# A chunked linear-attention kernel whose products into y are made in four quarters of 32 output rows

## The chip, the core and the metric

The kernel runs on one core of a Trainium2 chip. The metric is the device time of one execution in microseconds; the times given are the median, lowest and highest of three runs.

## The reference

Three stages follow each other, all in float32. The first is a recurrence over 768 steps for 4 batches and 8 heads of 48 dimensions; the change touches only this stage:

```python
for t in range(S):
    cur = einsum('bhd,bhe->bhde', u[None] * kt, vt)
    y[:, :, t] = einsum('bhd,bhde->bhe', rt, state + cur)
    state = wt[:, :, :, None] * state + einsum('bhd,bhe->bhde', kt, vt)
x = y as (3072 tokens, 384)
x = (sigmoid(x @ w_gate) * (x @ w_val)) @ w_out       # 384 -> 1536 -> 384
out = (maximum(x @ w_in, 0) ** 2) @ w_out2            # 384 -> 2048 -> 384
```

## The kernel before

**Tiling.** The 768 steps are cut into NC = 6 chunks of C = 128 steps, the 8 heads into G = 4 pairs. A *unit* n = c * G + g is one chunk and one pair of heads for all B = 4 batches; there are 24. HD = 96 is the width of a pair, D = 48 that of a head.

**One unit.** VectorE makes the decayed forms of r and k in blocks of four steps (`work_in_blocks`). TensorE transposes them (`transpose_block`, L609, and `tb`, L703, L724, L791); ScalarE copies them out as `rd` and `kd`, and sets parts aside as `rz` (L932) and `ks` (L937, L939, L964), while VectorE multiplies the decay into them level by level (`next_level`, L1253 to L1261). From `ks` and `rz` TensorE makes the attention weights of levels 2 to 6 (`pair_level`, called by `pair_levels`): levels 6, 5 and 4 with L617, whose outputs are 64, 32 and 16 rows each, and levels 3 and 2 with L623, in four quarters of 32 rows and 32 columns. ScalarE (`take_far`, L974) and VectorE (`near_weights`, L1285 and L1290) put them into `att`. Then `attend` (L674 to L686) makes y of the unit in a bank of PSUM: for each of 4 batches the product of `rd` with `state` (L683), 96 rows deep and 96 columns wide, and onto it, for each of two heads, the product of `att` with `vn` (L685), 128 rows deep and 48 columns wide. It waits for `near`, `far_ready` and `vn_in`, and its last matmul raises `y_done`; ScalarE's `take_y` (L988) copies y out. `key_value` (L691) makes the product that VectorE adds to the state (`decay_state`, L1298, `next_state`, L1307).

**Order.** Each engine's program is written by hand. In the first chunk (`first_chunk`) TensorE has nothing but the attention, and fills its waits with matmuls whose result nobody reads (`stay_awake`, L645). From the second chunk on (`chunk`), the attention of chunk c runs between the gated projection of chunk c - 1: a unit has nine slots, in each of which TensorE first does one step of the projection (`up` twice, `down` once, each of nine matmuls of 512 columns, L749 to L751) and then its part of the attention: transposes in slots 0 and 1, `key_value` of the unit before in slot 1, `pair_levels` in slot 5, `transpose_keys` (L671) in slot 6 and `attend` in slot 8. VectorE and ScalarE have the same slots. In the second chunk they also split the weights into high and low parts (`weights_lo`, L1388, and `split_weights`, L907). Behind the last unit of a chunk `transpose_rest` brings y to the form of the projection (L730, L734). Behind the last chunk stand the projections of the last chunk and the whole second pair of projections, with no attention in them; that part begins at about 650 us.

What `attend` writes and reads, in the code's own words:

```python
y = psum[:, bank, b * HD:(b + 1) * HD]
mm(y, rd_of(n)[:, b, :], state[:, g, b, :], start=True, stop=False, skip_group_check=True)
```

In `mm` the second argument is stationary, the third is moving.

Of the kernel before, what the change touches and what calls it, by code (L numbers as in the profile page):

```python
# [44 lines left out]
def at_least(eng, sem, value):  # L45

    if isinstance(value, int) and value <= 0:
        return
    eng.wait_ge(sem, value)


def build_program(nc, r, k, v, w, u, moe_w_gate, moe_w_val, moe_w_out, moe2_w_in, moe2_w_out, out):
    B, H, S, D = r.shape
# [6 lines left out]
    HD = 2 * D  # L60
# [26 lines left out]
    with ctx:  # L87
# [51 lines left out]
        vn = at.put("vn", [P, 2, B, HD])  # L139
# [18 lines left out]
        att = at.put("att", [P, B, 2, C])  # L158
# [3 lines left out]
        state = at.put("state", [HD, G, B, HD])  # L162
        near_mask = at.put("near_mask", [P, 2, 16])

        def in_first_chunk(n):
            return isinstance(n, int) and n < G
# [5 lines left out]
        def rd_of(n):  # L172
            return rd_early if in_first_chunk(n) and n % 2 == 1 else rd_usual
# [23 lines left out]
        psum = ctx.enter_context(nc.psum_tensor("psum", [P, 8, PSUM_COLS], F32))  # L197
# [403 lines left out]
        def _(pe):  # L601
            mm = nc.tensor.matmul
# [71 lines left out]
            def attend(n, c, g, bank=MISC):  # L674
                if bank == Y_EARLY:
                    at_least(pe, y_ready, n)
                pe.wait_ge(vn_in[g % 2], 32 * (2 * c + g // 2 + 1))

                pe.wait_ge(near.sem, near.after(n, 12))
                pe.wait_ge(far_ready, n + 1)  # L680
                for b in range(B):
                    y = psum[:, bank, b * HD:(b + 1) * HD]
                    mm(y, rd_of(n)[:, b, :], state[:, g, b, :], start=True, stop=False, skip_group_check=True)  # L683
                    for h in range(2):
                        last = mm(y[:, h * D:(h + 1) * D], att[:, b, h, :], vn[:, g % 2, b, h * D:(h + 1) * D],  # L685
                                  start=False, stop=True, skip_group_check=True)  # L686
                last.then_inc(y_done, 1)

            def key_value(n, parity, bank=MISC):
# [5 lines left out]
            def attention(c, g, slot):  # L695
                n = c * G + g
                if slot == 1 and g == 0:
                    pe.wait_ge(xlo_ready, c * KC)
                if slot == 0 and g > 0:

                    transpose_block(rf, tr_rf, TR, [(blk.sem, blk_after(n, "rF3")), (kh_ready, n)])
                    at_least(pe, y_ready, n)
                    nc.tensor.transpose(psum[0:HD, MISC, TB_COLS], tb[:, :, :], ident[:, :]).then_inc(tr_tb, 1)  # L703
                elif slot == 1:

                    transpose_block(kg, tr_kg, TR, [(blk.sem, blk_after(n, "kG0")), (td_ready, n + 1)])

                    key_value(n - 1, (g - 1) % 2)
                elif slot == 5:
                    pair_levels(n)  # L710
                elif slot == 6:
                    transpose_keys(n)
                elif slot == 8:
                    if g == G - 1:
                        pe.wait_ge(kh_ready, n + 1)
                        pe.wait_ge(ysm.sem, ysm.after(n, 7))
                        pe.wait_ge(y_ready, n)
                        transpose_x(c, 0)
                    attend(n, c, g)
# [75 lines left out]
            def first_chunk():  # L795
                transpose_early(0)
                for n in range(G):
                    pair_levels_early(n)
                    transpose_keys(n)
                    at_least(pe, y_ready, n)  # L800
                    if n + 1 < G:
                        stay_awake(Y_EARLY, 13)
                    else:


                        pe.wait_ge(ysm.sem, ysm.after(n - 1, 7))
                        transpose_x(0, 0)
                        transpose_x(0, 1)
                        stay_awake(Y_EARLY, 5)
                    attend(n, 0, n, Y_EARLY)  # L810
                    if n + 1 < G:
                        at_least(pe, sup.sem, sup.after(n - 1, 3))
                        pe.wait_ge(td_ready, n + 2)
                        pe.wait_ge(kh_ready, n + 1)
                        key_value(n, n % 2, KV_EARLY)
                pe.wait_ge(ysm.sem, ysm.after(G - 1, 7))
                pe.wait_ge(y_ready, G)
                pe.wait_ge(sup.sem, sup.after(G - 2, 3))
                transpose_x(0, 2)
                transpose_next(G, MISC)  # L820
# [680 lines left out]
```

## Time and profile before

| | |
|---|---|
| median of three runs | 1142.77 us (1141.04 to 1143.35) |
| the profiled execution's own time | 1142.19 us |
| its span | 1140.5 us |
| TensorE, matmuls | busy 1094.3 us, 96% of the span, 8248 records |
| TensorE, weight loads | busy 952.2 us, 83% |
| VectorE | busy 670.6 us, 59% |
| ScalarE | busy 501.0 us, 44% |
| mean granted clock of TensorE | 0.986 |

The span runs from the first to the last instruction on the core. PE is TensorE's matmuls, PEld its weight loads, DVE VectorE, ACT ScalarE, POOL GpSimd, SPq the queue of transfers that SyncE issues. L683 is line 683 of the kernel. A matmul's record is longer than the step from it to the next one, as matmuls are pipelined; what a group takes is read from starts. An f32 matmul leaves two pairs of records, each a weight load and a matmul. In a form, 96*128 96x96 is 96 rows and 128 stationary columns, with a moving operand of 96 rows and 96 columns.

### The profile page before, as it was taken

What the parts mean: (1) busy time and instruction counts of PE and PEld (TensorE: products, weight loads), DVE (VectorE), ACT (ScalarE), POOL (GpSimd) and SP (SyncE); (2) the same over time, 40 slices, a digit from 0 to 9 for tenths busy, and PEclk for the clock granted to TensorE, in tenths of its full rate; (3) what the DMA queues carried; (4) which work ended last, traced back from release to release, by engine and by line L of the source; (5) the groups of instructions that cost most, each with busy time, mean ns of one, the idle gap of its engine ahead of it and who ended that gap; (6) DMA issues with size and microseconds to landing.
All of it is one profiled execution on the core that took longest, in us unless ns stands there. A gap on an engine that the chain in (4) does not pass through costs nothing.

```text
span 1140.5 us, 21816 instructions
## 1 busy us (share of the span) xinstructions
PE 1094.3 (96%) x8248; PEld 952.2 (83%) x8248; DVE 670.6 (59%) x1726; ACT 501.0 (44%) x1055; POOL 22.9 (2%) x54
## 2 busy tenths in 40 slices
PE   4898999999999999999999999999999999999996
PEld 3887778888878887888888888899999999999995
DVE  5876897777767776776875544433333334333332
ACT  3653665555555545444545534433333333233322
POOL 3310000000000000000000000000000000000000
PEclk9978999999999999999999999999999999999999
DMA  4521111211111111111210070100102010020100
GB/s 154 181 83 35 36 36 36 64 36 40 43 55 43 42 48 52 46 46 37 64 36 15 4 270 5 56 1 1 56 1 56 1 56 1 1 55 0 28 0 28
DMA packets 63573, 52.68 MB, mean 46 GB/s; under 512 B 27120, under 2 KB 55920, under 8 KB 63472
## 3 DMA queue, kind: packets, MB, share of 16 engines
q1 hardware_dynamic: 63472, 51.32, 14.8%
q8 instruction: 64, 1.05, 0.4%
q14 instruction: 37, 0.30, 0.1%
HBM read 41.88 MB, written 9.44 MB: 45 GB/s over the span
## 4 chain that ended last, share of the span: by engine, by line
PE 87%; DVE 5%; ACT 3%; issue 2%; SPq 1%; DMA 1%; DVEq 0%; ACTq 0%
PE psum L749 24%; PE psum L751 23%; PE psum L750 23%; PE psum L617 4%; PE psum L685 3%; PE psum L683 2%; PE psum L609 2%; PE psum L623 1%; ACT rz L932 1%; PE psum L691 1%; SPq L439 1%; PE psum L645 1%; DVE att L1285 1%; PE psum L671 1%; DVE rd L1253 1%
## 5 line engine op out<-in xcount | busy, mean ns | idle before, releaser
L907 ACT CAST g_hi<-g_full 128x512 fp32r<-128x512 f32 x168 | 104.3, 621 | 211.6 <-DVE g_full L1400 134.7
L749 PE MATMUL psum<-x_hi,w_hi 128*128 128x512 f32 x432 | 176.7, 409 | 2.2 <-issue 1.6
L1450 DVE SCALAR_TENSOR_TENSOR g_full<-psum,g_full 128x512 f32<-128x512 f32 x96 | 66.6, 693 | 184.3 <-ACT g_full L1138 184.3
L751 PE MATMUL psum<-x_hi,w_lo 128*128 128x512 f32 x432 | 169.9, 393 | 0.0
L750 PE MATMUL psum<-x_lo,w_hi 128*128 128x512 f32 x432 | 169.4, 392 | 0.0
L1388 DVE TENSOR_TENSOR g_lo<-g_full,g_hi 128x512 fp32r<-128x512 f32 x168 | 115.8, 689 | 89.3 <-ACT g_hi L907 89.3
L1138 ACT ACTIVATE g_full<-psum 128x512 f32<-128x512 f32 x96 | 57.5, 599 | 194.3 <-PE psum L751 194.3
L749 PE MATMUL psum<-w_hi,g_hi 128*128 128x384 f32 x384 | 129.4, 337 | 0.7 <-DVE g_lo L1388 0.7
L751 PE MATMUL psum<-w_hi,g_lo 128*128 128x384 f32 x384 | 129.5, 337 | 0.0
L750 PE MATMUL psum<-w_lo,g_hi 128*128 128x384 f32 x384 | 129.0, 336 | 0.0
L932 ACT ACTIVATE rz<-rd,head_mask 96x256 f32<-96x256 f32 x220 | 99.9, 502 | 19.9 <-DVE rd L1253 19.7
L749 PEld LDWEIGHTS psum<-x_hi,w_hi 128*128 128x128 f32 x432 | 81.6, 189 | 18.9 <-issue 2.4
L751 PEld LDWEIGHTS psum<-x_hi,w_lo 128*128 128x128 f32 x432 | 81.5, 189 | 18.0
L750 PEld LDWEIGHTS psum<-x_lo,w_hi 128*128 128x128 f32 x432 | 81.8, 189 | 14.8
L749 PE MATMUL psum<-g_hi,w_hi 128*128 128x512 f32 x216 | 86.0, 398 | 0.0
L751 PE MATMUL psum<-g_hi,w_lo 128*128 128x512 f32 x216 | 84.4, 391 | 0.0
L750 PE MATMUL psum<-g_lo,w_hi 128*128 128x512 f32 x216 | 84.2, 390 | 0.0
L1400 DVE TENSOR_TENSOR g_full<-g_full,psum 128x512 f32<-128x512 f32 x72 | 49.2, 683 | 51.2 <-PE psum L751 50.6
L749 PEld LDWEIGHTS psum<-w_hi,g_hi 128*128 128x128 f32 x384 | 72.2, 188 | 5.3 <-DVE g_lo L1388 1.0
L750 PEld LDWEIGHTS psum<-w_lo,g_hi 128*128 128x128 f32 x384 | 72.1, 188 | 4.1
L751 PEld LDWEIGHTS psum<-w_hi,g_lo 128*128 128x128 f32 x384 | 72.0, 188 | 0.0
L1253 DVE TENSOR_TENSOR rd<-rd,total 96x256 f32<-96x256 f32 x110 | 46.0, 418 | 42.7 <-ACT rz L932 41.2
(140 smaller groups left out, 1939.7 us busy)
## 6 DMA issues: line engine op xcount, KB each, us to landing
w_raw<-in_moe_w_out SPq DMA_DIRECT2D x7, 768.0 KB, 7.3
vt<-in_v SPq DMA_DIRECT2D x48, 96.0 KB
vn<-in_v SPq DMA_DIRECT2D x48, 96.0 KB, 4.2
x_scratch<-x_out SPq DMA_DIRECT2D x18, 256.0 KB, 2.3
x_in<-x_scratch SPq DMA_DIRECT2D x6, 768.0 KB, 4.3
out_y<-o_sb SPq DMA_DIRECT2D x24, 192.0 KB
rt<-in_r SPq DMA_DIRECT2D x44, 96.0 KB
kt<-in_k SPq DMA_DIRECT2D x44, 96.0 KB
```

The costliest lines, as they stand in the source:

```text
L617: last = mm(psum[far_rows(l, i), FAR, far_cols(l, i, b, b + 1)], ks[l][:, b, h * i:h * (i + 1)], rz[l][:, b, :, h * i:h * (i + 1)], start= ...
L685: last = mm(y[:, h * D:(h + 1) * D], att[:, b, h, :], vn[:, g % 2, b, h * D:(h + 1) * D], start=False, stop=True, skip_group_check=True)
L749: mm(o, a_hi, b_hi, start=first, stop=False, skip_group_check=True)
L750: mm(o, a_hi, b_lo, start=False, stop=False, skip_group_check=True)
L751: return mm(o, a_lo, b_hi, start=False, stop=last, skip_group_check=True)
L907: return nc.scalar.copy(hi, src).then_inc(ready, 1)
L932: last = nc.scalar.activation(dst, src, ACT.Copy, scale=head_mask[:, head:head + 1])
L1138: nc.scalar.activation(g_full[:, f % 2, :], psum[:, h_bank(f), :], ACT.Relu).then_inc(relu_ready, 1)
L1253: tt(rv, rv, along(t[:, :, 0], [HD, x, h], 2), MUL).then_inc(lev_r.sem, 1)
L1388: return tt(lo, src, hi.bitcast(F32), SUB).then_inc(ready, 1)
L1400: tt(g_full[:, f % 2, :], g_full[:, f % 2, :], psum[:, VAL, :], MUL).then_inc(g_ready, 1)
L1450: nc.vector.scalar_tensor_tensor(g_full[:, f % 2, :], psum[:, h_bank(f), :], 0.0, g_full[:, f % 2, :], op0=ALU.max, op1=MUL).then_inc(q_re ...
```

## The change

`attend` makes each of its products in four matmuls, one for each quarter of 32 output rows. Each takes the 32 columns of `rd` or `att` that belong to these rows as stationary, and the same moving operand as before. The order is: four quarters of L683's product, then four of the first head, four of the second, then the next batch. So 12 matmuls a unit become 48. Waits, semaphores, banks, sums and all other lines stay; lines behind it move down by five (L683 becomes L684, L685 becomes L689).

```diff
--- before.py
+++ after.py
@@ -679,11 +679,16 @@
                 pe.wait_ge(near.sem, near.after(n, 12))
                 pe.wait_ge(far_ready, n + 1)
                 for b in range(B):
-                    y = psum[:, bank, b * HD:(b + 1) * HD]
-                    mm(y, rd_of(n)[:, b, :], state[:, g, b, :], start=True, stop=False, skip_group_check=True)
+                    for q in range(4):
+                        rows = slice(32 * q, 32 * q + 32)
+                        mm(psum[rows, bank, b * HD:(b + 1) * HD], rd_of(n)[:, b, rows], state[:, g, b, :],
+                           start=True, stop=False, skip_group_check=True)
                     for h in range(2):
-                        last = mm(y[:, h * D:(h + 1) * D], att[:, b, h, :], vn[:, g % 2, b, h * D:(h + 1) * D],
-                                  start=False, stop=True, skip_group_check=True)
+                        for q in range(4):
+                            rows = slice(32 * q, 32 * q + 32)
+                            last = mm(psum[rows, bank, b * HD + h * D:b * HD + (h + 1) * D], att[:, b, h, rows],
+                                      vn[:, g % 2, b, h * D:(h + 1) * D],
+                                      start=False, stop=True, skip_group_check=True)
                 last.then_inc(y_done, 1)
 
             def key_value(n, parity, bank=MISC):
```

## Rows read from the trace of the kernel before

**Rows 1.** The page: span, busy time of each engine, the chain that ended last.
```profile
span 1140.5 us, 21816 instructions
...
PE 1094.3 (96%) x8248; PEld 952.2 (83%) x8248; DVE 670.6 (59%) x1726; ACT 501.0 (44%) x1055; POOL 22.9 (2%) x54
...
PE 87%; DVE 5%; ACT 3%; issue 2%; SPq 1%; DMA 1%; DVEq 0%; ACTq 0%
```

**Rows 2.** Waits of TensorE, 107 to 660 us: who for whom, us, times, longest.
```profile
PE psum L617 <- ACT ks L939: 9.0, 7, 1.6
PE psum L749 <- issue: 1.6, 2, 0.9
```

**Rows 3.** Groups by form: rows*stationary columns, moving, count, busy us, mean ns.
```profile
L685 PE MATMUL psum<-vn,att 128*128 128x48 f32 x384 | 56.7, 271 | 0.0
...
L623 PE MATMUL psum<-rz,ks 96*32 96x32 f32 x1536 | 20.1, 204 | 1.6 <-ACT ks L964 1.6
...
L617 PE MATMUL psum<-rz,ks 96*16 96x32 f32 x768 | 16.3, 198 | 9.0 <-ACT ks L939 9.0
...
L617 PE MATMUL psum<-rz,ks 96*32 96x64 f32 x384 | 15.4, 224 | 0.0
```

**Rows 4.** Timeline of TensorE, one attend: start us, us, what.
```profile
127.01 0.39 PE L751 MATMUL psum<-g_hi,w_lo 128*128 128x512 f32 x1
127.24 0.36 PE L683 MATMUL psum<-state,rd 96*128 96x96 f32 x2
127.44 0.57 PE L685 MATMUL psum<-vn,att 128*128 128x48 f32 x4
...
129.84 0.48 PE L749 MATMUL psum<-x_hi,w_hi 128*128 128x512 f32 x1
130.16 0.40 PE L750 MATMUL psum<-x_lo,w_hi 128*128 128x512 f32 x1
```

**Rows 5.** Timeline of TensorE, one slot 5.
```profile
255.12 0.39 PE L751 MATMUL psum<-g_hi,w_lo 128*128 128x512 f32 x1
255.44 2.11 PE L617 MATMUL psum<-rz,ks 96*16 96x32 f32 x56
257.48 0.76 PE L623 MATMUL psum<-rz,ks 96*32 96x32 f32 x64
258.18 0.50 PE L749 MATMUL psum<-x_hi,w_hi 128*128 128x512 f32 x1
258.51 0.40 PE L750 MATMUL psum<-x_lo,w_hi 128*128 128x512 f32 x1
```

**Rows 6.** Timeline of TensorE in the first chunk, levels 4 and 5.
```profile
43.31 0.65 PE L617 MATMUL psum<-rz,ks 96*16 96x32 f32 x32
...
44.98 0.64 PE L617 MATMUL psum<-rz,ks 96*32 96x64 f32 x16
```

**Rows 7.** The chain that ended last, 36 to 120 us: start us, us, what.
```profile
54.67 0.43 PE psum L683 x2
...
70.32 0.49 PE psum L671 x4
...
95.23 1.16 DVE a_blk L1220
...
99.30 6.30 DMA wt<-in_w
```

**Rows 8.** Timeline of VectorE, four places; in brackets its wait and who ended it.
```profile
71.79 2.58 DVE L1285 COPY_PREDICATED att<-near_mask,psum 32x128 f32<-32x128 int32 x8 [4.35 <-ACT att L974]
...
137.24 0.42 DVE L1253 TENSOR_TENSOR rd<-rd,total 96x256 f32<-96x256 f32 x1 [0.58 <-ACT rz L932]
...
164.94 0.42 DVE L1253 TENSOR_TENSOR rd<-rd,total 96x256 f32<-96x256 f32 x1 [0.48 <-ACT rz L932]
...
272.50 0.69 DVE L1400 TENSOR_TENSOR g_full<-g_full,psum 128x512 f32<-128x512 f32 x1 [2.65 <-PE psum L751]
```

**Rows 9.** Windows of the first chunk: busy us (records), granted clock, DMA share.
```profile
56.50:66.70 10.20, 10.20 (x134) 0.50 0.64 204
```

## The prediction

> **What bounds the kernel now.** I read the page first. TensorE is busy for 1094.3 of 1140.5 us and carries 87% of the chain that ended last [rows 1]; what TensorE does less of is worth time, if nothing else then ends later. Next its waits between 107 and 660 us, the chunks in which the products into y stand: 7 waits of 9.0 us in total, for the last `ks` of a unit, and nothing else of weight [rows 2]. So in these chunks TensorE runs from one instruction to the next, but for one place in slot 5.
>
> Then the forms, by shape [rows 3]. 192 products are L685, 384 records: each f32 matmul is a weight load and a stream, twice. The products of the near levels (L623) have the form that the change gives to `attend`: 96 rows, 32 stationary columns, each quarter of the output rows in turn. So the trace has the new form already, with 32 moving columns where `attend` has 96 and 48.
>
> Last, one `attend` between two up and down projections [rows 4]. The last matmul ahead starts at 127.01, the first pair of L683 at 127.24, the next up projection at 129.84, its second matmul at 130.16. 24 pairs of load and stream take 2.60 us, 0.108 us a pair, and they do so for 48 moving columns as for 96: what sets the pace is the 128 stationary columns that each pair loads, not what it streams.
>
> **The new attend.** 12 matmuls become 48, 24 pairs become 96; the columns that are loaded stay the same in all (a quarter each), while every quarter streams all of the moving columns again. What this costs depends on how far the four quarters run side by side.
>
> *Side by side.* In slot 5, 64 pairs of L623 take 0.76 us [rows 5]; less one duration of 0.204 [rows 3], that is 0.556 us for 63 steps, 8.8 ns a step. With two quarters in turn, 32 pairs of 32 moving columns take 0.65 us and 16 pairs of 64 columns 0.64 us, both at full clock [rows 6]; less 0.198 and 0.224 [rows 3], 14.6 and 27.7 ns a step. Per quarter (two steps) this is 29.2 and 55.5 ns: 0.82 ns a moving column and 2.9 ns on top, with both quarters at it at once. Four quarters take 4 x 8.8 = 35 ns for 32 columns. I take the difference from 29 to be the load of 32 stationary columns (a quarter of 0.108 us is 27 ns, and 16 in the form with two quarters), which longer streams cover. Then a pair costs its quarter 82 ns with 96 columns and 42 ns with 48, and one batch 2 x 82 + 4 x 42 = 332 ns; four batches 1.33 us. If instead all four were slowed as 35 to 29, it would be 1.60 us; that end stays in the range. The other end, 96 steps of 8.8 ns or 0.84 us, I leave out, since the two-quarter rows show a quarter streaming for every one of its columns.
>
> *Going in and out.* From the last full matmul to the first of the narrow form: 255.12 to 255.44, 0.32 us, where it was 0.23 into L683 [rows 4, 5]. The first load is not covered: 0.03. The last quarter starts some 0.02 behind the first. Behind L623 the next up projection comes 0.70 us after its first pair, 0.55 of it steps and 0.03 the last stream: 0.12 us to empty; then 258.18 to 258.51, 0.33, to the second matmul, against 0.32 now. Sum: 0.32 + 0.03 + 1.33 + 0.02 + 0.12 + 0.33 = 2.15 us, where 127.01 to 130.16 is 3.15 us now. **An attend gives back 1.00 us**, 0.73 at the bad end. The Trainium skill (TensorEngine Tiling (Array Packing), Key Properties) says that a change of tiling mode drains TensorE; the 0.32 and the 0.12 us are this trace's price for it, and without a drain the gain would be some 0.2 us more.
>
> **What lets it through.** 24 attends, one a unit. In the chunks from 107 us on there are 20. Behind an attend the next units of VectorE's work are not tied to it, so TensorE moves 1 us nearer to them. In a usual unit VectorE waits 2.65 us for TensorE there (272.50) [rows 8]: enough for 1.00. In the chunk that also splits weights it has no such wait in two units; it waits for ScalarE's `rz`, which follows TensorE's transposes, 0.58 and 0.48 us (137.24, 164.94). Those two units give 0.58 and 0.48, then VectorE is late. The waits in slot 5 stay as they are: their chain starts from transposes behind the attend. Steady part: 18 x 1.00 + 0.58 + 0.48 = 19.1 us.
>
> In the first chunk TensorE is not always the last. Behind the attend of unit 1 the chain stays on TensorE from 54.67 to 70.32 [rows 7], and VectorE waits 4.35 us before L1285 [rows 8]: that attend counts. Unit 2 looks the same; I count it too. Unit 0's is followed by a chain on VectorE, and unit 3's lies beside a load that VectorE starts (95.23) and that lands at 105.6: both nothing. TensorE has half its clock (0.50, so 1.2 GHz) from 56.5 to 66.7 [rows 9], and each such stretch costs 5.1 us of TensorE's work; I let these stretches stand, so 2 x 1.0 = 2.0 us. Bounds: 0, if the longer idle times move one of them over the chain, and 5, if the two attends leave theirs.
>
> **Sum.** 19.1 + 2.0 = 21.1 us off the profiled execution's own 1142.2 us (its span is 1140.5): **1121.1 us**. The median of the runs shown is 1142.8, 0.6 above it, so that no correction is made. No DMA, semaphore or evacuation changes; ScalarE's `take_y` comes as far behind the attend as now.
>
> **Rivals.**
> *Two at a time.* The rows show four quarters side by side for 32 moving columns alone; with 64, never more than two. If long streams run two at a time, streaming takes 2 x 1.33 = 2.66 us and an attend 3.48, 0.33 more than now: 20 x 0.33 is +6.6, **1148.8 us**, slower. It decides from 2.33 us of streaming on, 1.75 times my 1.33. For it: 35 against 29 ns. Against it: that is 1.2 times, not 2, and nothing in the two-quarter rows grows faster than the columns.
>
> *A price per pair.* If each of 96 pairs cost a fixed time whatever it streams, the gain would be gone at (3.15 - 0.82)/96 = 24 ns. Then the time stays at **1142 us**. Against it: 8.8 ns a step in L623, 14.6 in L617. The Trainium skill (TensorEngine Tiling (Array Packing), Instruction Overhead) gives about 60 cycles to each matmul however few columns it has, and warns against tiling a small one; at 2.4 GHz that is 25 ns by estimate from the page, which is this rival. The trace disagrees with it by a factor of three.
>
> *Others end later.* VectorE and ScalarE absorb as much in the usual units as in those two, about 0.5 a unit: 20 x 0.5 + 1 = 11, **1131 us**. For it: slot 5 starts in every usual unit right behind `ks`. Against it: VectorE's 2.65 us.
>
> *It does not do what it says.* If the quarters were not put into columns of their own, nothing would run side by side; their outputs have the partitions of L623's, where the rows show that they do, so I give it no chance of its own.
>
> **Chances.** Forecast 0.80; others end later 0.07; a price per pair 0.06; two at a time 0.07. The range is that of the forecast. Low: 20 units by 1.05 and 5 us in the first chunk, 26 us: 1116. High: 18 x 0.73 + 1.06 = 14.2 and nothing in the first chunk: 1128. Under 0.2% (2.3 us, about what a measurement of this kernel can tell from none) is the second rival alone: 0.06. Slower 0.07, faster 0.80 + 0.07 = 0.87.
>
> **What would show it.** Right: 96 pairs in each attend within 1.3 to 1.4 us in the timeline, from the last full matmul to the next one's second 2.1 to 2.2 us; L1253 behind the first attends of the weight-splitting chunk no longer waits for ScalarE; TensorE's idle time for `ks` still about 9 us; the last 480 us unchanged. Wrong step by step: attends of 1.6 us say that four quarters share something; of 2.7, the first rival; new waits at L749, L617 or L683 between 107 and 660 us say that another engine is the last; other half-clock stretches before 108 us say that the 2.0 us was the wrong term.

## The result, and the profile after

| | before | changed |
|---|---|---|
| median of four runs each (lowest to highest) | 1142.72 us (1141.04 to 1143.35) | 1115.7 us (1114.39 to 1118.26) |
| ratio | | 0.9769 (95%: 0.9748 to 0.9789) |
| profiled execution: own time, span | 1142.19, 1140.5 us | 1116.28, 1114.6 us |

Faster by 27.0 us. The forecast was 1121.1 us, a gain of 21.1 us; the result lies 5.4 us under it and 0.3 us under the low end of its range (1116). The page of the changed kernel, for [rows 1]:

```profile
span 1114.6 us, 25272 instructions
...
PE 1064.1 (95%) x9976; PEld 915.0 (82%) x9976; DVE 670.6 (60%) x1726; ACT 501.8 (45%) x1055; POOL 23.2 (2%) x54
...
PE 83%; DVE 7%; ACT 4%; issue 2%; SPq 1%; DMA 1%; DVEq 0%; ACTq 0%
```

The other engines' busy time stands still. TensorE's falls by 30.2 us and the span by 25.9, and its share of the chain by 4 points: something else ends last in places where it did before. TensorE's waits from 100 to 660 us (who for whom, us, times, longest), for [rows 2]:

```profile
PE psum L617 <- ACT ks L944: 10.5, 7, 2.3
PE psum L754 <- issue: 1.4, 2, 0.8
PE psum L684 <- issue: 0.3, 1, 0.3
```

No new wait in the chunks with the projections (the 0.3 us of `issue` stands in front of L683 before, too); the one for `ks` in slot 5 goes from 9.0 to 10.5 us. Then the same attend of unit 4 as in [rows 4], in TensorE's timeline of the changed kernel (start us, us, what):

```profile
119.30 0.39 PE L756 MATMUL psum<-g_hi,w_lo 128*128 128x512 f32 x1
119.62 0.37 PE L684 MATMUL psum<-state,rd 96*32 96x96 f32 x8
119.81 0.35 PE L689 MATMUL psum<-vn,att 128*32 128x48 f32 x16
119.98 0.35 PE L684 MATMUL psum<-state,rd 96*32 96x96 f32 x8
...
120.82 0.35 PE L689 MATMUL psum<-vn,att 128*32 128x48 f32 x16
121.11 0.50 PE L754 MATMUL psum<-x_hi,w_hi 128*128 128x512 f32 x1
121.45 0.39 PE L755 MATMUL psum<-x_lo,w_hi 128*128 128x512 f32 x1
```

From 119.30 to 121.45 are 2.15 us, where 127.01 to 130.16 were 3.15 [rows 4]. The first batch takes 0.19 us for the state's product and 0.17 for both heads' (119.62, 119.81, 119.98), the ones behind it 0.17 and 0.17, so 0.34 us, where one took 0.67.

**Where the 25.9 us came from** can be read from three starts. The last full matmul ahead of unit 4's attend: 127.01 before, 119.30 now, 7.7 us by the end of the first chunk. The last one ahead of unit 23's (a transpose): 647.29 before, 622.38 now, so 520.28 us between the two became 503.08, another 17.2. The last attend itself gives 1.0 (2.85 to 1.86 us there, to the second matmul behind it). Sum: 25.9. Nothing is left for the stages behind.

The forecast had 2.0 where 7.7 came. TensorE by windows of the changed kernel (us, busy, records, granted clock, DMA share, GB/s) and then of the kernel before show what is different in the first chunk; [rows 9] is one of its stretches:

```profile
25.20:35.40 10.20, 9.03 (x42) 0.50 0.41 115
35.40:86.60 51.20, 41.80 (x906) 1.00 0.40 131
86.60:96.90 10.30, 9.05 (x96) 0.50 0.28 81
...
110.50:114.00 3.50, 3.50 (x73) 0.51 0.26 70
...
165.20:168.60 3.40, 3.40 (x73) 0.50 0.28 77
```
```profile
36.00:56.50 20.50, 17.63 (x244) 1.00 0.62 210
...
77.00:83.80 6.80, 6.80 (x63) 0.50 0.01 2
...
97.50:107.70 10.20, 8.96 (x34) 0.50 0.34 96
```

Before, TensorE ran at 0.50 (1.2 GHz) in three stretches between 36 and 108 us, 27.2 us in all. Now it has 2.4 GHz from 35.4 to 86.6 throughout, and of these 72 us one stretch of 10.3 us at half clock. It is not that there is less half clock in all: the changed kernel has further stretches at 25.2, 110.5 and 165.2, 27.4 us in all up to TensorE's last matmul against 27.2 before (mean granted clock 0.984 against 0.986). What moved is where they lie. The chain that ended last moved with it. Of the changed kernel:

```profile
54.29 1.48 DVE w_lo L1393 x2
56.13 0.49 ACT rz L937
...
57.89 0.81 ACT rz L937 x2
...
64.27 1.02 PE psum L617 x8
```

From 54.67 to 70.32 it lay on TensorE before [rows 7]; now most of these pieces are VectorE's and ScalarE's. The fourth attend starts at 86.03 us instead of 94.89. TensorE's timelines, before and then now:

```profile
94.89 0.43 PE L683 MATMUL psum<-state,rd_early 96*128 96x96 f32 x2 [2.22 <-DVE att L1290]
```
```profile
86.03 0.37 PE L684 MATMUL psum<-state,rd_early 96*32 96x96 f32 x8 [1.92 <-DVE att L1295]
```

### The profile page after: what moved, and what is told of

Its sections match the earlier page's. It is cut to its first block, busy times and chain, and to the rows that moved or that the text cites. A ratio compares the mean times of both kernels' runs of the same rounds, so it can differ in the third digit from the quotient of the medians.

```text
span 1114.6 us, 25272 instructions
## 1 busy us (share of the span) xinstructions
PE 1064.1 (95%) x9976; PEld 915.0 (82%) x9976; DVE 670.6 (60%) x1726; ACT 501.8 (45%) x1055; POOL 23.2 (2%) x54
## 4 chain that ended last, share of the span: by engine, by line
PE 83%; DVE 7%; ACT 4%; issue 2%; SPq 1%; DMA 1%; DVEq 0%; ACTq 0%
PE psum L754 24%; PE psum L756 23%; PE psum L755 23%; PE psum L617 4%; ACT rz L937 2%; PE psum L609 2%; PE psum L684 1%; PE psum L623 1%; PE psum L689 1%; SPq L439 1%; PE psum L696 1%; DVE att L1290 1%; DVE rd L1258 1%; DVE w_lo L1393 1%; PE psum L671 1%
## 5 line engine op out<-in xcount | busy, mean ns | idle before, releaser
L1258 DVE TENSOR_TENSOR rd<-rd,total 96x256 f32<-96x256 f32 x110 | 46.1, 419 | 42.6 <-ACT rz L937 41.1
```

The costliest lines, as they stand in the source:

```text
L1258: tt(rv, rv, along(t[:, :, 0], [HD, x, h], 2), MUL).then_inc(lev_r.sem, 1)
```

## The experiments

Two questions. What makes the first chunk faster than counted: A says that the narrow attends there do it; B, its rival, that the gain comes from the chunks behind. A1 adds that it comes through the clock, A2 that it is the shorter attend itself, A3 that the clock is not tied to TensorE's idle time. And what lets the quarters overlap: C says that it is enough for each to have its own columns, D that their order in the program decides, since a matmul that can't start holds up those behind it. Each expectation stands as it was written. "Own kernel before" is the kernel before in the same group of runs.

**Steady units only.** The old form in the first chunk.
```diff
+                if bank != Y_EARLY:
+                    for b in range(B):
+                        for q in range(4):
...
+                else:
+                    for b in range(B):
+                        y = psum[:, bank, b * HD:(b + 1) * HD]
...
```


> Narrow attends from the second chunk on, the old ones in the first chunk. Theory A (an attend gives back 1.00 us wherever TensorE is the last, and the 6 us beyond the forecast come from the first chunk): attends of 1.35 us from first to last start in 20 units, last full matmul ahead to second behind 2.15 us, unit to unit 0.98 us shorter, the first chunk as before with half clock at 56 to 67 and 77 to 84 us; time 1142.7 - 18.5 = 1124 us. Theory B (the 6 us come from the chunks behind, through something that the steps from unit to unit hide): 1119 us or less.


Measured: 1123.72 us (1120.66 to 1124.28), own kernel before 1142.97 (1135.21 to 1146.08), ratio 0.985 (0.9807 to 0.9893). So the steady units alone give 19.3 us, against 19.1 in the forecast. Unit 4 starts at 127.96 and the span from there to unit 23 is 502.43 us. The first chunk has its three half-clock stretches as before, and one of 6.9 us more from 37.0 us on; windows of TensorE:
```profile
57.60:67.80 10.20, 10.20 (x134) 0.50 0.59 183
...
78.00:84.90 6.90, 6.90 (x69) 0.51 0.01 2
...
98.50:108.80 10.30, 9.06 (x35) 0.50 0.35 96
```

**First chunk only.** The same with `bank == Y_EARLY`.


> Narrow attends in the first chunk alone. Theory A: the fourth attend starts at 86 us in place of 94.9, the second chunk's first attend 7.7 us earlier than before, the rest as before: 1135 us. Theory B: 2 us less than before, 1140.7.


Measured: 1134.08 us (1133.37 to 1137.07), ratio 0.9933 (0.9911 to 0.9955), 8.9 us for four attends. The fourth attend starts at 86.78 and the half-clock stretches are short:
```profile
53.90:57.30 3.40, 3.40 (x94) 0.50 0.30 96
...
70.90:74.30 3.40, 3.40 (x100) 0.50 0.03 7
...
88.00:91.40 3.40, 2.78 (x36) 0.50 0.13 36
```
The two halves of the change add up: 19.3 + 8.9 = 28.1 off 1142.97 gives 1114.8. So the excess belongs to the narrow attends of the first chunk, and each half-clock stretch in it is 3.4 us where it was 6.8 or 10.2. The kernel before comes near to this time by itself now and then: its fastest execution of 19 took 1135.21 us.

**Old attend, TensorE kept busy (many fillers).** If the clock alone does it, the old attends should gain too when TensorE does not stand idle ahead of them.
```diff
-                        stay_awake(Y_EARLY, 13)
+                        stay_awake(Y_EARLY, 31 if n > 0 else 13)
...
-                        stay_awake(Y_EARLY, 5)
+                        stay_awake(Y_EARLY, 23)
```


> The kernel before, with 18 more filler matmuls ahead of the attends of units 1, 2 and 3 of the first chunk, so that TensorE does not stand idle for 2.2 us there. Theory A1 (the first chunk's gain is the clock: idle time ahead of an attend, together with what the old attend is, makes it fall, and its half-clock stretches cost 5 and 3.4 us): no half clock from 36 us to about 90, the fourth attend at 87 to 89 us, about 1137 us. Theory A2 (the gain is the shorter attend itself on the chain): the clock stays full but the time stays within 1 us of 1142.7. Theory A3 (the clock does not depend on this idle time): half-clock stretches stay where they were, 1142.7 or a little more.


Measured: 1140.15 us (1136.73 to 1143.62), ratio 0.9993 (0.9971 to 1.0014). In the profiled execution (1137.9 us) the clock is full from 35.3 to 113.8 us, but the fillers end late and TensorE is in the way of its own attends (55.51, 73.82, 91.14; unit 4 at 122.93). It does not separate the theories: it brings a cost with it.

**Fewer fillers, old attend.** 25 and 12 for 31 and 23.


> The kernel before with the fillers that the filled new kernel has (12 more ahead of the attends of units 1 and 2, 7 more ahead of unit 3's), so that both have the full clock where the chain runs and differ in the attend alone. If the first chunk's gain is mostly the clock, the fourth attend starts within 2 us of the filled new kernel's 86.1 us and the whole is near 1135 us. If it is mostly the attend on the chain and what it lets the others start earlier, 88.5 us or later, 1138 us or more.


Measured: 1138.98 us (1133.29 to 1145.43, 12 runs), own kernel before 1140.43, ratio 0.9992 (0.997 to 1.0013). By the median this is the expectation's case against the clock (1138 us or more); by the profiled execution, below, it is the one for it.

**Fewer fillers, changed kernel.** The same 25 and 12 on top of the change, in two groups of runs.


> The new kernel with 12 more filler matmuls ahead of the attends of units 1 and 2 and 7 more ahead of unit 3's, 1.4 and 0.8 us of the 2.2 and 1.9 us that TensorE stands idle there. Theory A1 (idle time there makes the clock fall): no half clock between 36 and 97 us, and since the chain there lies on VectorE and ScalarE in the changed kernel, the time stays within 2 us of 1115.7, with a smaller spread. Theory A3 (no tie): stretches as in the changed kernel.

> The filled new kernel again. If the fillers pay: 1 to 2 us under the changed kernel run beside it. If not: within 1 us.


Measured: 1113.99 us (1113.35 to 1116.04), ratio 0.9753 (0.9717 to 0.9788), and again 1114.22 (1113.88 to 1115.75), ratio 0.9771 (0.9743 to 0.9798).

**The changed kernel again**, beside the last one.


> The changed kernel once more, on the same chip as the next one: 1115.7 us, its half-clock stretches of the first chunk at other places than in its first profile.


Measured: 1116.45 us (1114.23 to 1121.07), ratio 0.9798 (0.9766 to 0.9831). The fillers are worth 2.2 us of the median, within the spread of its six runs; what they do is narrow that spread from 6.8 to 1.9 us.

The profiled executions of the old attend and of the narrow one with fewer fillers have full clock from 40.0 us up to the fourth attend. First the old attend, windows and then timeline (in brackets TensorE's wait), and below it the narrow one:
```profile
34.40:89.00 54.60, 53.35 (x740) 1.00 0.39 126
...
86.40 0.43 PE L683 MATMUL psum<-state,rd_early 96*128 96x96 f32 x2 [0.67 <-DVE att L1290]
```
```profile
40.00:101.50 61.50, 54.53 (x939) 1.00 0.33 101
...
86.07 0.37 PE L684 MATMUL psum<-state,rd_early 96*32 96x96 f32 x8 [0.37 <-DVE att L1295]
```
At the same clock the old attends reach the fourth one 0.33 us later and unit 4 at 118.53 instead of 118.44. So in these two executions the length of the attend is worth 0.3 us up to the fourth attend. The 0.1 us at unit 4 is no clean comparison: on the way both have a stretch at half clock, 10.3 us from 89.0 and some 7 us from 101.5. This execution of the old attend took 1133.29 us, the fastest of its twelve. Fillers alone do not bring it about: the other eleven took 1135.8 to 1145.4. Nor does the mean clock sort them. Two had 0.990 and took 1137.49 and 1138.61 us, the profiled one had 0.989; the ten executions of *first chunk only* had 0.986 to 0.993, and nine of them took 1133.4 to 1134.3. So that the rest of the gain is the clock, and the clock alone, rests on one pair of profiled executions. It is the best reading of the traces, and not shown for the medians.

**Quarter by quarter.** Same 96 pairs, but the quarter is the outer loop in each batch: state, head 0, head 1 of quarter 0, then quarter 1. Six pairs of one quarter stand in a row.
```diff
+                    for q in range(4):
+                        rows = slice(32 * q, 32 * q + 32)
+                        mm(psum[rows, bank, b * HD:(b + 1) * HD], rd_of(n)[:, b, rows], state[:, g, b, :],
...
+                        for h in range(2):
+                            last = mm(psum[rows, bank, b * HD + h * D:b * HD + (h + 1) * D], att[:, b, h, rows],
...
```


> The new kernel with the quarter as the outer loop inside a batch: six pairs in a row go to the same 32 columns before the next quarter's. Theory C (TensorE looks ahead over the pairs of a busy quarter to those of the next one, far enough for 18 pairs): attend as in the changed kernel, 1.36 us, 1115.7 us. Theory D (it looks ahead over a few pairs only, two being what the changed kernel needs at most of the same quarter): quarters overlap less, attend between 2 and 5 us; at 2.7 us the gain is gone, 1143 us.


Measured: 1155.45 us (1155.21 to 1157.0), ratio 1.0142 (1.01 to 1.0184): slower than before. An attend takes 4.03 us. C is out. TensorE's timeline of it:
```profile
264.00 0.35 PE L684 MATMUL psum<-state,rd 96*32 96x96 f32 x2
264.19 0.21 PE L687 MATMUL psum<-vn,att 128*32 128x48 f32 x1
264.20 0.27 PE L684 MATMUL psum<-state,rd 96*32 96x96 f32 x1
264.24 0.24 PE L687 MATMUL psum<-vn,att 128*32 128x48 f32 x2
264.31 0.25 PE L684 MATMUL psum<-state,rd 96*32 96x96 f32 x1
```
The second quarter starts 0.20 us behind the first (264.00, 264.20), when the first quarter's third pair does, though its columns are free all the time. A batch takes 0.8 us so, against 0.34; from the first pair to the last it is 3.24 us, against 1.36.

**Heads together.** The state's product in four quarters as in the change, then both heads of a quarter behind each other: four pairs in a row.
```diff
+                    for q in range(4):
+                        rows = slice(32 * q, 32 * q + 32)
+                        for h in range(2):
+                            last = mm(psum[rows, bank, b * HD + h * D:b * HD + (h + 1) * D], att[:, b, h, rows],
...
```


> The new kernel with both heads of a quarter behind each other: the products of state stay four quarters in turn (two pairs a quarter), those of att come as four pairs a quarter. Theory D, now with a size: a pair goes to its quarter when fewer than three or four pairs of that quarter are unfinished, and all pairs behind it wait; with three or four this gives the 3.5 and 2.87 us around the 3.24 us measured for six pairs in a row. For four in a row it gives 1.52 us with three and 1.36 with four; about 1116 to 1120 us. Theory D' (any run of more than two pairs of one quarter stops the overlap of the whole): 2.2 us or more, some 1133 us.


Measured: 1118.14 us (1115.83 to 1121.67), ratio 0.9792 (0.9751 to 0.9832); 1.42 us from the first to the last pair of an attend, against 1.36, and inside what D gives.

**Quarter outermost.** All four batches of a quarter, then the next quarter: 24 pairs in a row.
```diff
+                for q in range(4):
+                    rows = slice(32 * q, 32 * q + 32)
+                    for b in range(B):
...
```


> The quarter is the outermost loop, so that 24 pairs in a row go to the same 32 columns. Theory D: almost nothing overlaps, 4.8 to 5.0 us an attend (5.3 with no overlap at all: 96 pairs, 32 of 82 ns and 64 of 42 ns), 2.2 us more than the kernel before in 20 units and up to 24, 1190 us or more. Theory C is out already.


Measured: 1197.24 us (1196.02 to 1198.45), ratio 1.0478 (1.043 to 1.0526). Its timeline:
```profile
281.22 0.35 PE L684 MATMUL psum<-state,rd 96*32 96x96 f32 x2
281.41 0.34 PE L687 MATMUL psum<-vn,att 128*32 128x48 f32 x4
281.58 0.33 PE L684 MATMUL psum<-state,rd 96*32 96x96 f32 x2
...
286.07 0.33 PE L687 MATMUL psum<-vn,att 128*32 128x48 f32 x4
286.33 0.50 PE L752 MATMUL psum<-x_hi,w_hi 128*128 128x512 f32 x1
```
A quarter's batch takes 0.36 us (281.22 to 281.58), a little over the 2 x 0.082 + 4 x 0.042 = 0.33 of the forecast's working for one quarter: the four quarters stand behind each other but for their seams, and it is 4.97 us from the first pair to the last. First to last pair over the four orders, with pairs of a quarter in a row:

| pairs in a row | 2 (the change) | 4 | 6 | 24 |
|---|---|---|---|---|
| first to last pair, us | 1.36 | 1.42 | 3.24 | 4.97 |
| device time, us | 1115.7 | 1118.1 | 1155.5 | 1197.2 |

With D alone, a pair that is given to its quarter when fewer than three or four of that quarter are unfinished, and holds up all behind it otherwise, gives 1.36 to 1.52 us for four in a row, 2.87 to 3.50 for six and 4.8 to 5.0 for 24. That count is fitted to the 3.24 us, an estimate. What is shown is that four in a row cost nearly nothing and six more than double the time. Whether it is the count of pairs that decides, or how long they keep their quarter busy, stays open: the four in a row were those of `att` alone, 4 x 42 = 168 ns of streaming, and the two of `state` are 164 ns, while six in a row are 332 ns.

**Two halves of 64 columns.**
```diff
-                    for q in range(4):
-                        rows = slice(32 * q, 32 * q + 32)
+                    for q in range(2):
+                        rows = slice(64 * q, 64 * q + 64)
```


> Two halves of 64 stationary columns in place of four quarters: 48 pairs an attend. If a pair costs its part of the array the longer of its stream (82 and 42 ns) and its load (64 columns, half of 0.108 us, so 54 ns), a batch takes 2 x 82 + 4 x 54 = 380 ns and an attend 1.5 us: 0.16 us more than with quarters, about 1119 us. If loads of the two halves do not run beside each other (48 x 54 ns = 2.6 us), the gain is gone: 1142 us.


Measured: 1120.27 us (1117.49 to 1120.95), ratio 0.9806 (0.9772 to 0.984). First to last pair 1.58 us, the attend 2.39. From the old form's 2.50 us to 1.58 is most of the gain, four quarters take 0.22 more off. The expectation had 1.5 us, a little short.

**`key_value` too**, in three quarters of 32 rows (its product has 96).
```diff
-                    last = mm(psum[0:HD, bank, b * HD:(b + 1) * HD], kh[:, b, :], vn[:, parity, b, :],
+                    for q in range(3):
+                        rows = slice(32 * q, 32 * q + 32)
+                        last = mm(psum[rows, bank, b * HD:(b + 1) * HD], kh[:, b, rows], vn[:, parity, b, :],
```


> The new kernel with the key-value products (96 stationary and 96 moving columns, 8 pairs in 0.81 us a unit) in three quarters of 32 as well. Streams: 8 x 82 ns = 0.66 us; between full matmuls in slot 1 the narrow form costs 0.09 us more to go in and about 0.1 us to empty, so 0.05 to 0.1 us a unit more than now, 1116 to 1118 us. If going in and out were free there: 0.15 us a unit less, 1112.5 us.


Measured: 1121.49 us (1120.45 to 1122.71), ratio 0.9833 (0.9805 to 0.9861), 5.0 us over the changed kernel beside it (1116.45). The expectation had the sign and not the size. Timelines, first with three quarters, then of the changed kernel:
```profile
235.42 0.60 PE L609 MATMUL psum<-ident,kg 128*96 128x128 f32 x4
235.95 0.86 PE L698 MATMUL psum<-vn,kh 128*32 128x96 f32 x24
236.74 0.50 PE L756 MATMUL psum<-g_hi,w_hi 128*128 128x512 f32 x1
```
```profile
235.20 0.60 PE L609 MATMUL psum<-ident,kg 128*96 128x128 f32 x4
235.63 0.84 PE L696 MATMUL psum<-vn,kh 128*96 128x96 f32 x8
236.25 0.49 PE L754 MATMUL psum<-g_hi,w_hi 128*128 128x512 f32 x1
```
1.32 us against 1.05, 0.27 a unit; 20 units make 5.4. The old form takes 0.62 us for 8 pairs, 77 ns each: 96 columns to load and 96 to stream, about as long as each other, so little is hidden that quarters could win. I had taken 0.81 us for it, from the first chunk. Going in costs 0.10 us more (235.42 to 235.95, against 0.43), and the 24 pairs with their emptying take 0.79 us where the 8 took 0.62.

## Why the prediction was right, and where it was not

**What bounds it, and the new attend: right.** 2.15 us forecast, 2.15 measured; streaming 1.33 and 0.02 of stagger forecast, 1.36 from the first pair to the last; in 0.32; from the last pair to the next full matmul 0.13, and 0.34 to the second (0.12 and 0.33 forecast). 82 and 42 ns a pair and quarter hold. The rates came from a form with 32 moving columns and two that have two quarters, and they carried over to 96 and 48. *Two at a time* (2.66 us of streaming) and *a price per pair* (24 ns) are out: 96 pairs in 1.36 us are 14 ns each, with all the streaming in them. The Trainium skill (TensorEngine Tiling (Array Packing), Instruction Overhead) gives each matmul some 60 cycles whatever its columns. Read as a price paid one matmul after the other, these rows disagree, as L623's did. Read as a floor within each quarter, they do not test it: there a pair takes 57 ns on average here, and took 35 in L623, both above the 25 ns of the estimate, so that the forecast's "disagrees by a factor of three" holds for the first reading alone. The Trainium skill's rule that a change of mode drains TensorE (the same page, Key Properties) fits the rows: in `key_value`, which had little to win, going in costs 0.10 us of the 0.27 that are lost, and emptying is some part of the other 0.17.

**What lets it through: right.** A usual unit went from 26.22 to 25.24 us, 0.98 where the forecast has 1.00. The two units with less were forecast at 0.58 and 0.48; in the changed kernel run again, with full clock there, they gave 0.58 and 0.46 (27.20 to 26.62, 27.70 to 27.24), and VectorE's waits at L1258 behind those attends are gone:
```profile
127.62 0.41 DVE L1258 TENSOR_TENSOR rd<-rd,total 96x256 f32<-96x256 f32 x1
...
154.86 0.41 DVE L1258 TENSOR_TENSOR rd<-rd,total 96x256 f32<-96x256 f32 x1
```
In a usual unit VectorE still waits for TensorE, 1.65 us in the changed kernel where it was 2.65 [rows 8], so *others end later* is out:
```profile
285.95 0.69 DVE L1405 TENSOR_TENSOR g_full<-g_full,psum 128x512 f32<-128x512 f32 x1 [1.65 <-PE psum L756]
```
19.1 us forecast; 18.2 in the first profiled execution, which had one stretch of 3.4 us at half clock on the way (165.2), 18.9 in the later one, 19.3 by the medians of the kernel with steady units only.

**The first chunk: wrong, and it is the term that missed.** The steps read "that attend counts ... I count it too" and "I let these stretches stand, so 2 x 1.0 = 2.0 us". It was 7.7 us, 9.0 in the second profiled execution and 8.9 with the first chunk changed alone, beyond my bound of 5. Two things failed. The stretches at 0.50 did not stand: 27.2 us of them between 36 and 108 us became 10.3, and none was left where the chain had lain on TensorE. And by the traces what held the chain there from 54.67 was such a stretch (56.5 to 66.7), more than the attend's length: with full clock VectorE and ScalarE are the last in the changed kernel, and the attend's 1.0 us gives 0.3 up to the fourth one. With the old attend and fillers TensorE is the last from 62.9 to 80.9 even at full clock, so the 0.3 is the difference of two kernels with fillers. So the sum of the forecast would have been 19.1 + 0.3 plus the clock, whose size it had no means to give. I had written down that a stretch costs 5.1 us, and named "other half-clock stretches before 108 us" as what would show this term wrong; I gave the case no chance and no room in the low end, since I had no row that said which way they would move. That low end had 5 us for the first chunk for another reason, two attends that leave theirs; that the result came within 0.3 us of it is luck to that extent.

**Not in the prediction: the order.** I took quarters in turn from L623 and asked only whether they share something. The loops the other way round give the same 96 pairs and a loss of 12.5 and 56 us against the kernel before beside them. That case had no rival of its own; it did not apply to this change, but it is the condition of its gain.

**Open: why narrow attends shorten the stretches.** TensorE's idle time ahead of the third attend is the same (2.28 us before at 76.00, 2.17 at 70.86). It isn't that the attend is shorter either: quarter by quarter, an attend is longer than the old one, and yet its stretches are 3.4 us:
```profile
71.90:75.30 3.40, 3.40 (x66) 0.51 0.03 7
...
89.00:92.40 3.40, 3.40 (x69) 0.50 0.10 22
```
and unit 4 starts at 121.79, 5.2 us ahead of before. With the quarter outermost they are 3.4 us as well. So the length goes with the form, 32 stationary columns at a time, in all stretches between 36 and 100 us of the profiled executions with that form but one (10.3 us from 86.6 in the first). It is a tendency and not a rule: beyond these limits the narrow form with fillers has some 7 us from 101.5, and the old form with many fillers 3.4 us from 113.8; with 64 columns both 3.4 us (from 51.6) and 10 us (from 86) occur. What in the form does it was not tried, and where the idle times fall against the stretches was not varied by itself.

## What to carry to other kernels

Before an f32 product is split by output rows, compare what a pair loads with what it streams: 128 columns against 96 and 48 gave 1.0 us of 3.15, 96 against 96 lost 0.27. Put the quarters in the innermost loop; two pairs of one quarter in a row were best here, four of the short ones cost nearly nothing. And where a stretch at half clock lies beside the work that is changed, price it both as staying and as going, and put the range around both.

## What the runs showed of the hardware

- Side by side is a matter of order: 2, 4, 6 and 24 pairs of one quarter in a row took 1.36, 1.42, 3.24 and 4.97 us for the same 96 pairs.
- How long TensorE stays at 1.2 GHz between 36 and 100 us goes with the form of its attends, from a few profiled executions: 6.8 to 10.3 us a stretch with 128 stationary columns, 3.4 with 32 but for one. The kernel before scatters over 1135 to 1148 us from one execution to the next.
- Where half clock lies counts for more than how much there is: 27.4 us of it in the changed kernel's first profile against 27.2 before, and the first chunk was 7.7 us shorter. Before, a stretch of 10.2 us lay where the chain ran over TensorE; with full clock there, the chain ran over VectorE and ScalarE.
